# Overflow lists by one-hot products, first weights and logits moved into attention, and a second mixture computed by token

## The edit

The overflow lists of phases 0 and 2 are no longer written to a table by indirect DMAs and read back: VectorE makes one-hot entries for them, and TensorE multiplies these with the tiles that it already has for the other lists, in slots (0, 2) and (1, 7). The computation of their columns leaves the time before the first slot. The first expert's `w1` and 22 of the 24 units' logits are transferred during attention. Where a phase isn't scored (1 and 2, the second mixture), the second layer gives its result by token, hidden activations stationary and weights moving, in two halves (128 and 112 tokens), and is neither copied nor turned. The entries of the lists are laid out by unit. In slot (0, 0) ScalarE splits both halves of the next tokens ahead of the second weights, the number and place of dummy transposes ahead of the first slot change, and GpSimd's drain stands at the start of the last slot.

```diff
@@ -106,6 +107,7 @@
             retired = running_products(nc, A, a_end, qk, turner, load_qk, load_v, a, w_route, emb, tau, ident, causal, after,
                              ones, iota, iota_b, part_no, token_hi, resets, down, wr2, banks, bank, NCH)
 
+            raw1 = sbuf(outer, "raw1", [P, KC, F], side="right")
             sqs = sbuf(att, "sqs", [P, 2, 2, W])
             inv = sbuf(att, "inv", [P, 2, W])
             rk = sbuf(att, "rk", [P, 2, W])
...
@@ -192,7 +195,14 @@
                 next_qk(UNITS - 1, 1)
                 store(UNITS - 4, 0)
                 next_v(UNITS - 1, 1)
-                for u in range(UNITS - 3, UNITS):
+                sp.dma_start(raw1[:, :, :], w1a[0].rearrange("(c p) f -> p c f", p=P)).then_inc(first_w1, 16)
+                store(UNITS - 3, 1)
+                sp.wait_ge(logits_summed, 1)
+                sp.wait_ge(x_squared, UNITS - 1)
+                sp.sem_inc(sp_carrier, 1)
+                sp.dma_start(xbuf[0:(UNITS - 2) * T, DM:].rearrange("(u t) e -> t u e", t=T),
+                             logits[:, 1:UNITS - 1, E + 1:]).then_inc(early_stored, 16)
+                for u in range(UNITS - 2, UNITS):
                     store(u, u % 2)
 
             @block.gpsimd
@@ -374,7 +384,7 @@
                 carry(UNITS - 2, 0)
                 dve.wait_ge(logit_copied, UNITS)
                 dve.tensor_reduce(logits[:, 1:UNITS - 1, 0:NR], shares[:, 1:UNITS - 1].rearrange("p u g e -> p u e g"),
-                                  AX_X, ALU.add)
+                                  AX_X, ALU.add).then_inc(logits_summed, 1)
                 mask(UNITS - 1, 1)
                 dve.wait_ge(logit_copied, UNITS + 2)
                 dve.tensor_reduce(logits[:, UNITS - 1:, 0:NR], shares[:, UNITS - 1:].rearrange("p u g e -> p u e g"),
@@ -451,11 +461,11 @@
         consts = (token_hi, down, iota, iota_b, part_no, resets, after, ones)
         mixtures(nc, xbuf, out, x_stored, [16 * (UNITS // 2 + 1 + par) for par in range(2)], logits, consts, ident,
-                 wr2, banks, w1a, w2a, w1b, w2b)
+                 wr2, banks, w1a, w2a, w1b, w2b, raw1, first_w1, early_stored)
     return nc
 
 
-WARM = (28, 12, 12)
+WARM = (28, 12, 5)
 TURN = ((0, 1.0), (1, -1.0), (1, 1.0), (0, 1.0))
...
@@ -864,7 +874,7 @@
         if before is not None:
             sp.wait_ge(before.ph.lo1_ready, before.j * 2 + 2)
             sp.sem_inc(self.carrier, 1)
-        sp.dma_start(self.raw1[:, :, :], w1).then_inc(ph.loaded1, 16)
+            sp.dma_start(self.raw1[:, :, :], w1).then_inc(ph.loaded1, 16)
         if before is not None:
             sp.wait_ge(before.ph.lo2_ready, before.j * 2 + 2)
             sp.sem_inc(self.carrier, 1)
...
@@ -1001,7 +1012,7 @@
     CHUNK = 6
     LOW = E * SUB
     PASSES = ((0, 0), (1, 0), (0, 1))
-    STORED = {0: (0, 11), 1: (11, 17), 2: (17, UNITS)}
+    TURNS_AT = ((0, 5), (1, 1))
     UE, EU = [P, UNITS, E], [P, E, UNITS]
     with ExitStack() as ctx:
         def sbuf(name, shape, dt=F32):
...
@@ -1092,13 +1105,9 @@
         @block.sync
         def _(sp):
-            sp.dma_start(xbuf[:, DM:].rearrange("(u t) e -> t u e", t=P), logits[:, 1:, E + 1:]
-                         ).then_inc(table_stored, 16)
+            sp.dma_start(xbuf[(UNITS - 2) * P:, DM:].rearrange("(u t) e -> t u e", t=P),
+                         logits[:, UNITS - 1:, E + 1:]).then_inc(table_stored, 16)
             weights.load(sp, Slot(phases[0], 0, 0, 0, 0), None, 0)
-            sp.wait_ge(blank_set, 1)
-            for over in (phases[0], phases[2]):
-                sp.dma_start(over.table, blank[:, 0:over.OVER * SUB, :].rearrange("p c e -> p (c e)")
-                             ).then_inc(over.table_cleared, 16)
 
             def body(slot, before, older, nxt, later):
                 ph = slot.ph
...
@@ -1207,25 +1205,13 @@
                 pool.sem_inc(pool_carrier, 1)
                 if later is not None:
                     gather(later)
-                if (ph.n, slot.at) == (2, "close1"):
-                    pool.drain()
                 if slot.at == "loop" and slot.b == 1:
-                    pool.wait_ge(ph.overflow_loaded, 16)
+                    pool.wait_ge(ph.over_ready, 2)
                     pool.sem_inc(pool_carrier, 1)
-                if ph.n == 0 and slot.at in STORED:
-                    store_overflow(ph, range(*STORED[slot.at]))
-                if (ph.n, slot.at) == (1, 7):
-                    store_overflow(phases[2], range(0, 8))
-                if (ph.n, slot.at) in ((2, 0), (2, 1)):
-                    store_overflow(ph, range(slot.at * 8 + 8, slot.at * 8 + 16))
-                if (ph.n, slot.at) in ((0, 3), (2, 2)):
-                    pool.wait_ge(ph.overflow_stored, 16 * UNITS)
-                    pool.sem_inc(pool_carrier, 1)
-                    pool.dma_start(ph.lists[:, E:, :, :].rearrange("p j s e -> p (j s e)"), ph.table
-                                   ).then_inc(ph.overflow_loaded, 16)
 
             for par in range(2):
                 pool.wait_ge(x_stored[par], x_stores[par])
+            pool.wait_ge(early_stored, 16)
             pool.wait_ge(table_stored, 16)
             pool.wait_ge(rows_clear, 3)
             pool.sem_inc(pool_carrier, 1)
@@ -1250,10 +1236,19 @@
                     if u == 0 and low == 0:
                         pe.matmul(pL[:, TOTAL:ENTRY], ones[:, :], running[:, :, UNITS - 1], start=True, stop=True)
                     last = pe.matmul(pL[:, into:into + (high - low) * LOW], spot[:, u, :],
-                                     entry[:, low * LOW:high * LOW, u],
+                                     entry[:, u, low * LOW:high * LOW],
                                      start=(u == 0), stop=(u == UNITS - 1))
                 if units[-1] == UNITS - 1:
                     last.then_inc(done, 1)
+
+            def list_over(ph, units):
+                n = 5 * SUB * ph.OVER
+                pe.wait_ge(ph.over_entered, 1)
+                for u in units:
+                    last = pe.matmul(pL[:, LATE:LATE + n], spot[:, u, :], over_entry[:, u, 0:n],
+                                     start=(u == 0), stop=(u == UNITS - 1))
+                if units[-1] == UNITS - 1:
+                    last.then_inc(ph.over_listed, 1)
 
             def turn_x(slot, s):
                 ph = slot.ph
@@ -1288,16 +1283,46 @@
                                                  start=(c == 0 and (s, m) == PASSES[0]),
                                                  stop=(c == KC - 1 and (s, m) == PASSES[-1]))
                     last.then_inc(ph.h_made, 1)
-                    if before is not None and g < SUB:
+                    if before is not None and before.ph.scored and g < SUB:
                         turn_y(before, g)
                 if (ph.n, slot.at) in ((0, 3), (1, 3)):
                     rank_tokens(phases[ph.n + 1])
                 if (ph.n, slot.at) in ((1, 0), (1, 5)):
                     pe.wait_ge(weighed, 2 if slot.at == 0 else 3)
                 pe.wait_ge(ph.lo2_ready, slot.j * 2 + 2)
+                if ph.scored:
+                    by_channel(slot, before, nxt)
+                else:
+                    by_token(slot, before, nxt)
+
+            def wait_hidden(slot, f):
+                if f % 2 == 0:
+                    pe.wait_ge(slot.ph.h_lo, slot.j * NG + (f // 2 + 1))
+
+            def turn_next(before, nxt, s):
+                pe.wait_ge(nxt.ph.gathered[nxt.b][s], nxt.i * 16 + 16)
+                if before is not None:
+                    pe.wait_ge(before.ph.y_ready, before.j * SUB + (s + 1))
+                turn_x(nxt, s)
+
+            def list_part(ph, slot, f):
+                if 1 <= f <= UNITS // CHUNK:
+                    units = range((f - 1) * CHUNK, f * CHUNK)
+                    if (ph.n, slot.at) == (0, "close0"):
+                        list_tokens(phases[1], 0, 2, ENTRY, listed, units)
+                    if (ph.n, slot.at) == (0, 2):
+                        list_over(ph, units)
+                    if (ph.n, slot.at) == (1, 7):
+                        list_over(phases[2], units)
+                    if (ph.n, slot.at) == (1, 0):
+                        list_tokens(phases[1], 2, 5, GATE, gated, units)
+                    if (ph.n, slot.at) == (1, 5):
+                        list_tokens(phases[2], 0, 5, ENTRY, listed, units)
+
+            def by_channel(slot, before, nxt):
+                ph, N, b = slot.ph, slot.ph.CAP, slot.b
                 for f in range(FC):
-                    if f % 2 == 0:
-                        pe.wait_ge(ph.h_lo, slot.j * NG + (f // 2 + 1))
+                    wait_hidden(slot, f)
                     for c in range(KC):
                         for s, m in PASSES:
                             last = pe.matmul(turned(c)[:, 0:N], w2p[m][:, b, f, c * P:(c + 1) * P], hT[s][:, f, 0:N],
@@ -1306,35 +1331,40 @@
                         if f == FC - 1 and c in (1, KC - 1):
```

(167 more changed lines are left out.)

36 lines of the change are left out of this document (18 added, 18 removed).

## The program it belongs to

```python
# linear attention with a complex decay, 4 x 8 heads, 768 tokens, head dimension 48
for t in range(S):
    new_re = ar * S_re - ai * S_im
    new_im = ar * S_im + ai * S_re
    S_re, S_im = (new_re + outer(k_t, v_t), new_im)
    y[:, :, t] = q_t @ S_re
x = y as (3072 tokens, 384)

# first mixture, 8 experts, w1 (8, 384, 1024), w2 (8, 1024, 384), tokens with x @ w_skip > 0 only
logits = xc @ w_gate;  e_idx = argmax(logits);  gate_w = softmax(logits)[e_idx]
x[do_compute] = xc + gate_w * (relu(xc @ w1[e]) @ w2[e])

# second mixture, 8 experts, all tokens
logits = (x / |x|) @ (emb / |emb|).T / tau;  e_idx = argmax(logits);  gate_w = softmax(logits)[e_idx]
out = gate_w * (relu(x @ w1[e]) @ w2[e])
```

## Where the time went without the edit

| | before |
|---|---|
| median of 3 runs | 819.97 us (818.15 to 820.92) |
| the profiled execution, its span | 822.28 us, 820.5 us |
| busy: TensorE, VectorE, ScalarE, GpSimd | 83%, 79%, 60%, 34% of the span |
| mixtures' first instructions | 350.2 us |
| both first weight loads issued, second one landed | 350.64 and 352.56 us, 368.22 us |
| load of `raw1` or `raw2`, median from issue to landing | 7.2 to 7.8 us |
| TensorE busy, 392 to 500, 560 to 600 and 700 to 800 us | 100%, granted clock 1.00 |
| TensorE's granted clock, 350 to 361 us | 0.58 |
| last product of a second layer starts | 811.61 us |

### One profiled run, no edit

The page is one execution under the profiler, slowest core; times in us unless marked ns, Lnnn a source line. Parts: engine busy times, 40 slices in busy tenths (PEclk is TensorE's granted clock), DMA queues, the critical chain, the costliest instruction groups (busy, mean ns, idle before and its releaser), DMA issues.

```text
span 820.5 us, 18889 instructions
## 1 busy us (share of the span) xinstructions
PE 681.1 (83%) x7224; PEld 640.8 (78%) x7224; DVE 644.7 (79%) x1227; ACT 493.2 (60%) x705; POOL 276.6 (34%) x235
## 2 busy tenths in 40 slices
PE   0625352099999999939999999999999999999996
PEld 0413131089888888838999999999999999999996
DVE  7998999999999999776668657757787676667661
ACT  7688888566676666444666555555554555455550
POOL 3200000011111111037688556534334228765322
PEclk9765655599999999959999999999999999999998
DMA  7221311018843333186665666665675566656720
GB/s 188 65 65 44 87 43 29 0 59 157 162 125 96 110 109 114 39 196 229 223 204 199 210 235 201 228 187 202 197 254 178 203 203 219 202 184 226 249 93 29
DMA packets 80219, 123.97 MB, mean 151 GB/s; under 512 B 14826, under 2 KB 62454, under 8 KB 79968
## 3 DMA queue, kind: packets, MB, share of 16 engines
q1 hardware_dynamic: 71392, 106.48, 42.8%
q0 software_dynamic: 8768, 16.72, 5.8%
HBM read 111.35 MB, written 13.84 MB: 153 GB/s over the span
## 4 chain that ended last, share of the span: by engine, by line
PE 50%; DMA 3%; issue 2%; DVE 1%; ACT 1%; POOLq 0%; SPq 0%; POOL 0%; DVEq 0%
PE banks L1286 22%; PE banks L1303 22%; DMA raw<-w2a 3%; PE banks L1268 2%; PE banks L1261 2%; PE banks L1271 1%; PE banks L1252 1%; ACT w_hi L884 1%; DVE w_lo L895 0%; SPq L867 0%; POOLq L1211 0%; DVE mix_xT_lo L1592 0%; POOL out L1182 0%; POOLq L1006 0%; DVE mix_hT_lo L1583 0%
## 5 line engine op out<-in xcount | busy, mean ns | idle before, releaser
L1286 PE MATMUL banks<-mix_xT_hi,w_hi 128*128 128x240 f32 x576 | 162.3, 282 | 2.8 <-DVE mix_xT_lo L1592 2.8
L1303 PE MATMUL banks<-mix_hT_hi,w_hi 128*128 128x240 f32 x576 | 163.1, 283 | 0.2 <-DVE w_lo L895 0.2
L1303 PE MATMUL banks<-mix_hT_lo,w_hi 128*128 128x240 f32 x576 | 158.6, 275 | 0.0
L1286 PE MATMUL banks<-mix_xT_lo,w_hi 128*128 128x240 f32 x576 | 158.6, 275 | 0.0
L1286 PE MATMUL banks<-mix_xT_hi,w_lo 128*128 128x240 f32 x576 | 158.2, 275 | 0.0
L1303 PE MATMUL banks<-mix_hT_hi,w_lo 128*128 128x240 f32 x576 | 158.0, 274 | 0.0
L699 PE MATMUL banks<-sq,ident 128*128 128x288 f32 x104 | 49.9, 664 | 81.6 <-ACT sq L616 81.6
L1286 PEld LDWEIGHTS banks<-mix_xT_hi,w_hi 128*128 128x128 f32 x576 | 109.0, 189 | 3.2 <-issue 3.2
L1303 PEld LDWEIGHTS banks<-mix_hT_hi,w_hi 128*128 128x128 f32 x576 | 109.1, 189 | 0.5 <-DVE w_lo L895 0.4
L1303 PEld LDWEIGHTS banks<-mix_hT_lo,w_hi 128*128 128x128 f32 x576 | 109.2, 190 | 0.0
L1286 PEld LDWEIGHTS banks<-mix_xT_hi,w_lo 128*128 128x128 f32 x576 | 109.1, 189 | 0.0
(11 more groups left out here) (225 smaller groups left out, 1511.7 us busy)
## 6 DMA issues: line engine op xcount, KB each, us to landing
raw<-w1b SPq DMA_DIRECT2D x16, 1536.0 KB, 7.5
raw<-w2b SPq DMA_DIRECT2D x16, 1536.0 KB, 7.2
raw<-w1a SPq DMA_DIRECT2D x8, 1536.0 KB, 7.6
raw<-w2a SPq DMA_DIRECT2D x8, 1536.0 KB, 7.8
ring<-a SPq DMA_DIRECT2D x9, 864.0 KB, 4.9
qk<-q SPq DMA_DIRECT2D x48, 96.0 KB, 2.3
qk<-k SPq DMA_DIRECT2D x48, 96.0 KB, 2.3
vt<-v SPq DMA_DIRECT2D x24, 192.0 KB, 2.5
```

The source lines that it names most:

```text
L1286: last = pe.matmul(pU[g % TURNS][:, n * N:(n + 1) * N], w1p[m][:, b, c, f * P:(f + 1) * P], xT[s][:, c, 0:N], start=(c == 0 and (s, m) == ...
L1303: last = pe.matmul(turned(c)[:, 0:N], w2p[m][:, b, f, c * P:(c + 1) * P], hT[s][:, f, 0:N], start=(f == 0 and c % 2 == 0 and (s, m) == PAS ...
```

## Measured

The kernel now needs 3.0% more time.

The changed kernel takes 845.12 us (median of 9 runs, 841.63 to 848.35) against 820.57 us for the kernel before (10 runs): a ratio of 1.0298, 95% interval 1.0276 to 1.0320. It is 3% slower, where 1.5% faster was forecast. The profiled execution took 840.83 us, less than the other runs; its span is 839.1 us.

What follows compares the result with a forecast made beforehand. TensorE, busy without a gap from about 392 to 811.9 us at clock 1.00, was taken as the bound; 3.5 + 1.4 + 9.9 + 4.3 - 3 - 4.2 = about 12 us gained, so 808 us, 80% range 803.5 to 813.

Steps and rivals of the forecast that it cites:

- The step that failed: Body: two overflow lists of 24 products at 87 ns add 4.2 us, since VectorE has slack and TensorE none.
- The start: Before the first expert product: weights' load lands near 360 us, VectorE ends near 368, product starts near 369; 3.5 us gained.
- The products by token: Second layer, second mixture: 48 products of 384 columns replace 72 of 240, 8.26 us a slot instead of 8.06; 3 us more.
- the output transposes: Body: fifteen slots of the second mixture lose two groups of output transposes of 0.33 us, 9.9 us gained.
- the strongest way to be slower: Second layer: wide products stream at 205 ns each, adding 1.6 us to each of 16 slots, near 834 us; slower 0.03.
- The list products: Body, TensorE: two overflow lists of 24 products at 0.52 / 6 = 87 ns add 4.2 us.
- The end: Tail: with the drain a slot earlier and no transposes, the last scatter is issued some 4.3 us earlier.
- The early weights and logits: Start: first weights brought in during attention, so the second weights' load lands near 360 us; first expert product near 369.
- The gap before the second expert: Start of the mixtures: a gap of about 1.4 us before the second expert goes.

## Afterwards

### Why the prediction was wrong

**The main cause.** The forecast was 808 us; the measured time is 845.1 us. The change stores the list entries so that TensorE reads them side by side, and has VectorE write them across that layout, 160 or 240 bytes apart. An operation on 384 values went from 0.35 to about 2.0 us, one on 576 takes 2.9 us. Letting VectorE write the same table in the order of memory, and read its inputs with the wide step instead, with nothing else altered, brought the kernel from 845.1 to 818.5 us, 0.27% faster than the kernel before (0.13% to 0.41%). Going back to the old layout, with all the rest of the change kept, gave 821.1 us.

**The step that failed** was the sentence that the two overflow lists add only TensorE's 4.2 us "since VectorE has slack and TensorE none". VectorE's part was given no price. It was 12.4 us in slot (0, 1), slot 1 of phase 0, from 404.7 to 417.1 us, and 12.2 us in slot (1, 6), from 671.05 to 683.26 us. They stand directly ahead of work that TensorE needs at once, so 6.2 and 10.5 us of gaps opened. In the kernel before VectorE was busy for 79% of the time from 560 to 600 us and for 65% from 700 to 800 us. A slot of 17.5 us then has slack on average, but not at one point for 12 us. Even with the writes in the order of memory, where the same work takes 6 us, a gap of 4.2 us stayed in slot (1, 7), so the step fails there too, not only for the layout. The line of the diff that changed the layout was read as TensorE's affair. The start had the same hole. The forecast was that the first expert product comes 3.5 us earlier, since the weights' load moves into attention and VectorE's list building grows by only "about 1 us of small operations". But the five entry operations grew from 1.5 to 7.5 us (two took 0.94 and 1.62 us and three 4.97 in the chain), and the 3.5 us became 0.1.

**What the gaps cost beyond their length.** Between the first and the last expert product the profiled execution took 461.9 us instead of 439.3. The waits in it grew from 1.6 to 23.5 us; transposes, products and lists together should have saved about 5 us. That leaves some 6 us for TensorE's lower clock, and its products show them: the 18 after the 6.2 us gap took 3.74 us and the 18 after the 10.5 us gap 3.97 us, instead of 2.02, about the ratio of the two levels, 1.2 and 2.4 GHz. The other 2 us were lost at the start, behind no gap in the slots. The granted clock was 0.81 from 405 to 420 us and 0.82 from 680 to 700 us, 1.00 in the same stretches before. With the gain at the end this makes the 18.6 us between the two profiled executions; the medians are 24.5 us apart, and the rest is in no trace, since the changed kernel's profiled execution was its fastest. The view of stretches, kernel before and then changed (us, busy time of TensorE's products and weight loads, VectorE, ScalarE and GpSimd, granted clock, DMA share, GB/s):

```profile
680.00:700.00 20.00, 20.00 (x181) 20.00 (x180) 11.93 (x20) 10.11 (x13) 16.04 (x14) 1.00 0.57 187
```
```profile
680.00:700.00 20.00, 16.20 (x113) 15.48 (x114) 14.61 (x17) 4.25 (x5) 5.51 (x4) 0.82 0.29 107
```

**The clock at the start: a term put at nothing.** The change also cuts the dummy transposes right ahead of the first slot from 12 to 5. The forecast put nothing for that: it counted the earlier start of the first product as time gained, whatever the clock. In the changed kernel the clock was at the lower level until about 376.8 us, and the first 20 products cost 2.0 us more; before, it was at the higher level from 368.8 us, ahead of the first product at 372.62. Both kernels profiled with the 12 dummy transposes there, the one before and the one with the second layer by token alone, began their products at the higher level, and all four with 5 at the lower. The waits ahead of the start differ as well, and no run changed the transposes alone, so the cause stays open.

**The products by token: right, with a small miss in size.** The second layer by token was to add 3 us over 16 slots, with 48 products of 384 columns at 172 ns each. They took 174 ns, 8.37 us a slot instead of 8.06, so 5 us over 16 slots. With the output transposes gone, forecast at 9.9 us, a slot takes 17.1 instead of 17.5 us. That they stream badly, the strongest way to be slower that was named, did not happen. But this part put alone on the kernel before gave 823.0 against 820.9 us. There GpSimd's drain held the end (9.97 us idle, as before), and between the first and the last product new waits of 3.8 us took most of the 4.9 us that the slots should have gained; 0.2 us were left, and 1 us is unexplained.

**The list products: mis-sized both ways.** The overflow lists were priced at 87 ns for each of 48 products, 4.2 us. The row used for it shows products of 48 columns read 48 bytes apart; those of the overflow lists have 120 columns and are read side by side in the changed layout, where they took 55 ns, 2.6 us in all. Read 48 bytes apart they took 210 ns, 7.4 us more over the 48, which is why the old layout gave 821.1 us and not the 809 to 817 that was expected of it. The old layout was therefore no free alternative.

**The end: right.** Moving GpSimd's drain a slot earlier and dropping the last transposes was to bring the end 4.3 us nearer. From the last product to the end of the span it took 4.7 us instead of 8.6, a gain of 3.9 where 4.3 was forecast.

**The early weights and logits: right in mechanism, and of little use.** The cast of the second weights began at 355.98 us instead of 368.25, and the mixtures began 2.2 us earlier; attention wasn't slowed by the load. The first expert product was forecast near 369 us. With the old layout put back it began at 368.87 us, with the new layout written in the order of memory at 370.21. But there the lower clock took all of it: the 24th product started at 375.21 us, in the kernel before at 375.27. The gap before the second expert, forecast to save 1.4 us, did go, and a wait of 0.5 us for the second layer's weights came instead (0.2 us before, 1.1 us with the writes in the order of memory).

**Why 808 us was missed even with the failed step mended.** With the writes in the order of memory the kernel took 818.5 us, 10.5 more than forecast. Its trace shows the 4.2 us gap, some 3 us of lower clock behind it, a start worth nothing instead of 3.5 us, and 2 us more for the products by token; the list products give 1.5 us back. Together that is about 11 us, an estimate from its rows, and none of these terms was taken out by a run of its own.

### What to carry to other kernels

Where one engine writes a table and another reads it in the other direction, someone pays for the step, so price both sides from a row with that step before choosing a layout; here 2.9 us an operation on the writer's output, 1.2 us on its input, and 0.16 us more a product on TensorE. If the layout is right for the reader, walk through it in memory order on the writer. And price every operation added to an engine "with slack" at the place where it stands: the question is what waits right behind it. A product that starts earlier is worth only what the clock at that point leaves of it: here 2.4 us of a head start were gone after 23 products at the lower level.

### What the runs showed of the hardware

- VectorE, 16-bit values, two tensor inputs: on 576 values 0.45 us with all operands side by side, 1.2 us with the output side by side and one input 48 bytes apart, 2.9 us with the output 240 bytes apart (in the middle case the other input repeats one value along the columns). With a single tensor input the three take 0.37, 0.76 and 1.55 us, so the two slow ones a little over half. On 384 values written 160 bytes apart 2.0 us, so 5 ns a value at either step.
- The fast case runs from 0.35 us (384 values) to 0.45 us (576), 0.53 ns a value. The Trainium skill, "VectorE: DVE Perf Modes", section "What auto-detection actually checks", says that the rate of two values a cycle asks for 16-bit tensors with a step of one; the trace agrees that it is lost here. Losing it alone explains a factor of two, not the six measured.
- For the rest the Trainium skill, "SBUF — State Buffer", section "Door 1: The DMA port swizzle", says that each access that crosses to a new line of 16 bytes pays a penalty. Both wide steps and TensorE's 48 bytes cross one at every value; the trace agrees in direction. That output and input pay differently (2.9 us at 240 bytes against 1.2 us at 48) is in the runs only; no run has the same step on both sides, so the side and the size of the step aren't separated.
- TensorE's moving operand, 16-bit values read 48 bytes apart: 48 columns 0.52 us / 6 = 87 ns, 80 columns 0.86 us / 6 = 143 ns, 120 columns 210 ns, that is 1.75 to 1.8 ns a column at a granted clock of 1.00. Side by side 120 columns took 55 ns, 0.46 ns a column, a quarter.
- The changed kernel's other executions took up to 7.5 us more than the profiled one, with a mean granted clock of 0.901 to 0.908 against 0.910; before, the spread was 4.8 us. The gaps may bring the clock down for varying times; this wasn't tested.
